# Heads transposed raw as one q|k tile and split afterwards, with a new order of the first window, in a fused attention and MoE kernel

**Profile.** How to read it: one execution, slowest core, us unless ns; L and a number is a source line. 1 busy time by engine, 2 the same in 40 slices (tenths; PEclk the granted TensorE clock), 3 DMA queues, 4 the chain that set the end, 5 groups by cost and what they waited for, 6 DMA issues and landing times.

```text
span 1075.8 us, 20729 instructions
## 1 busy us (share of the span) xinstructions
PE 1036.8 (96%) x6960; PEld 980.8 (91%) x6960; DVE 700.1 (65%) x1622; ACT 598.4 (56%) x1213; POOL 574.0 (53%) x844
## 2 busy tenths in 40 slices
PE   5888889999999999999999999999999999999998
PEld 4878788999999999999999999999998999889997
DVE  6777777777767777777777542546658665775542
ACT  6566666766666666667666433343455445554432
POOL 6566667756657657657566421234445443444342
PEclk9999999999999999999999999999999999999999
DMA  6324231212212131211211021242213512231201
GB/s 185 96 75 127 80 76 40 50 50 49 47 52 57 30 80 29 62 47 37 61 43 45 23 80 37 75 149 79 66 52 100 175 46 72 79 126 51 80 20 58
DMA packets 112007, 74.97 MB, mean 70 GB/s; under 512 B 64544, under 2 KB 96288, under 8 KB 111904
## 3 DMA queue, kind: packets, MB, share of 16 engines
q1 hardware_dynamic: 111904, 73.66, 24.7%
HBM read 55.05 MB, written 9.44 MB: 60 GB/s over the span
## 4 chain that ended last, share of the span: by engine, by line
PE 86%; DVE 6%; issue 3%; ACT 3%; POOL 1%; DMA 0%; SPq 0%; DVEq 0%; ACTq 0%; POOLq 0%
PE acc_ps L664 19%; PE tr_ps L731 15%; PE sc_ps L758 11%; PE acc_ps L676 9%; PE acc_ps L646 6%; PE sc_ps L593 6%; PE acc_ps L758 5%; PE tr_ps L607 5%; PE acc_ps L696 4%; PE acc_ps L622 3%; DVE prob L1066 1%; DVE neg_max L1052 1%; DVE uo_lo L1189 1%; PE acc_ps L631 1%; PE acc_ps L648 1%
## 5 line engine op out<-in xcount | busy, mean ns | idle before, releaser
L1303 POOL TENSOR_SCALAR prob<-prob,row_inv,p_add 128x576 f32<-128x576 f32 (+1 forms) x160 | 133.4, 834 | 130.6 <-DVE row_inv L1081 130.6
L1362 POOL TENSOR_TENSOR g_lo<-gate,g_hi 128x384 fp32r<-128x384 f32 x96 | 103.3, 1086 | 106.1 <-ACT g_hi L964 106.1
L664 PE MATMUL acc_ps<-x_hi,w_hi 128*128 128x288 f32 x512 | 156.2, 305 | 3.2 <-POOL x_lo L1349 3.2
L664 PE MATMUL acc_ps<-x_lo,w_hi 128*128 128x288 f32 x512 | 150.9, 295 | 0.0
L664 PE MATMUL acc_ps<-x_hi,w_lo 128*128 128x288 f32 x512 | 150.9, 295 | 0.0
L1066 DVE SCALAR_TENSOR_TENSOR prob<-sc_ps,thresh,prob 128x576 f32<-128x576 f32 (+1 forms) x160 | 129.4, 808 | 19.8 <-ACT prob L806 19.7
L958 ACT ACTIVATE gate<-h_sb 128x384 f32<-128x384 f32 x96 | 50.5, 526 | 163.1 <-DVE h_sb L1203 163.1
L1052 DVE TENSOR_REDUCE neg_max<-sc_ps 128x1 f32<-128x576 f32 (+1 forms) x160 | 119.9, 749 | 21.8 <-PE sc_ps L593 21.8
L1203 DVE TENSOR_TENSOR h_sb<-tr_ps,part_sb 128x384 f32<-128x384 f32 x96 | 53.2, 554 | 120.9 <-PE tr_ps L731 120.8
L818 ACT CAST pt_hi<-tr_ps 128x512 fp32r<-128x512 f32 (+1 forms) x160 | 87.4, 546 | 69.4 <-PE tr_ps L607 68.4
L806 ACT ACTIVATE prob<-sc_ps,neg_max 128x576 f32<-128x576 f32 (+1 forms) x160 | 119.2, 745 | 12.1 <-DVE neg_max L1052 10.3
(11 more groups left out here) (130 smaller groups left out, 2866.3 us busy)
## 6 DMA issues: line engine op xcount, KB each, us to landing
w_f<-in_moe_w_in_dram SPq DMA_DIRECT2D x48, 256.0 KB, 4.4
wo_f<-in_moe_w_out_dram SPq DMA_DIRECT2D x24, 512.0 KB, 3.7
k_st<-k_st SPq DMA_DIRECT2D x62, 144.0 KB, 2.5
u_dram<-u_sb SPq DMA_DIRECT2D x32, 144.0 KB, 1.7
out_dram<-o_sb SPq DMA_DIRECT2D x18, 256.0 KB, 2.4
qk_nat<-in_q_dram SPq DMA_DIRECT2D x32, 128.0 KB, 2.1
qk_nat<-in_k_dram SPq DMA_DIRECT2D x32, 128.0 KB, 2.4
v_raw<-in_v_dram SPq DMA_DIRECT2D x32, 128.0 KB, 2.2
```

The source lines that it names most:

```text
L664: last = nc.tensor.matmul(acc[:, 0:HALF], w[:, kt, m * P:(m + 1) * P], x[:, kt, cols], start=(kt == 0 and w is hi and x is x_hi), stop=(kt ...
L1303: nc.gpsimd.tensor_scalar(p, p, row_inv[0:m, s % 2:s % 2 + 1], p_add[0:m, :], ALU.mult, ALU.add).then_inc(normed, 1)
L1362: nc.gpsimd.tensor_tensor(g_lo[g % 2][:, quarter, :], gate[:, quarter, :], g_hi[g % 2][:, quarter, :].bitcast(F32), ALU.subtract).then_inc ...
```

**Old kernel.**

- median of 3 runs: 1078.27 us (1077.33 to 1078.38)
- the profiled execution: 1077.63 us, its span 1075.8 us
- PE busy: 1036.8 us, 96%
- DVE, ACT, POOL busy: 700.1, 598.4, 574.0 us (65%, 56%, 53%)
- chain that ended last: PE 86%, DVE 6%, issue 3%, ACT 3%, POOL 1%
- of it, transposes of q and k (L622): 3%
- k_st<-k_st copies: 62 of 144 KB, 2.5 us to landing

**Computes.**

```python
def _attn_ref(q, k, v, tau):                      # q, k, v: (4, 8, 576, 64)
    scale = 1.0 / np.sqrt(q.shape[-1])
    scores = scale * np.matmul(q, k.transpose(0, 1, 3, 2))
    thresh = np.max(scores, axis=-1, keepdims=True) - tau
    scores = np.where(scores >= thresh, scores, -1000000000.0)
    scores = scores - np.max(scores, axis=-1, keepdims=True)
    attn = np.exp(scores)
    attn = attn / (np.sum(attn, axis=-1, keepdims=True) + 1e-09)
    return np.matmul(attn, v)

def _moe_ref(x, w1, w2, w3, w_out):               # x: (2304, 512); d_ff = 1024
    a = x @ w1
    b = x @ w2
    h = a * b @ w3
    return h @ w_out

def _moe2_ref(x, w_in, w_out):                    # d_ff = 2048
    h = x @ w_in
    g = h * (1.0 / (1.0 + np.exp(-h)))
    return g @ w_out
...
x = attn_out.transpose(0, 2, 1, 3).reshape(B * S, H * D)
return _moe2_ref(_moe_ref(x, ...), ...)
```

**Patch.** q and k are loaded side by side into one tile of 128 columns and transposed raw: four transposes of 128 rows and one of 64 for each head (q lands in partitions 0 to 63, k in 64 to 127). ACT moves the result out with a scale per partition (1/8 for q, 1 for k), and then makes the high part of both in one copy, POOL the low part in one subtraction. Five DMA copies place the parts: k high twice, k low twice, q low once. For the first head, ACT, DVE and POOL do these copies. The job that was in two places of a head's slots (q in slot 0, k and the remainders in slot 1) is in slot 0 alone.

In window 0, w34 jobs are cut in halves of 12 matmuls put behind the rest of a slot, and accumulate in bank 1, which they share only with the second half of P times V and one w3t job; all other jobs there use bank 0. The first window has its own order on PE, in which the scores stand ahead of the transposition in slots with P times V and some of the jobs behind the scores. DVE takes four of the low-part subtractions of x from POOL.

```diff
-    W34_FIRST = 2
-    W34_AT = {}
-    w34_todo = [("w3t", 0, 0), ("w3t", 0, 1)]
+    W3T_AT, W34_AT = {}, {}
     for n in range(KF):
-        for e in range(2):
-            w34_todo += [("w34", n, e)] + ([("w3t", n + 1, e)] if n < KF - 1 else [])
-    for s in range(W34_FIRST, SLOTS):
-        if w34_todo and (s == 2 or s % NT != 2 or w34_todo[0][0] == "w3t"):
-            W34_AT[s] = w34_todo.pop(0)
-    assert not w34_todo
+        W3T_AT[5 * n + 1 if n > 0 else 2], W3T_AT[5 * n + 3] = ("w3t", n, 0), ("w3t", n, 1)
+    for n in range(2 * KF):
+        job = ("w34", n // 2, n % 2)
+        at_slot = 5 * (n // 2) + (3 if n % 2 == 0 else 5)
+        if n in (0, 2 * KF - 3, 2 * KF - 2, 2 * KF - 1):
+            W34_AT[{0: 4, 2 * KF - 3: 35, 2 * KF - 2: 38, 2 * KF - 1: 39}[n]] = (job, 0, KF)
+        else:
+            W34_AT[at_slot], W34_AT[at_slot + 1] = (job, 0, KF // 2), (job, KF // 2, KF)
     W2_REST = max(W34_AT) + 1
+    assert NT == 5 and KF == 8 and W2_REST == SLOTS
     SCALE = 1.0 / 8.0
...
     thr_add, _ = place("thr_add", [P, 1], F32)
+    qk_scale, _ = place("qk_scale", [P, 1], F32)
     den_add, _ = place("den_add", [P, 1], F32)
...
     v_raw, _ = place("v_raw", [P, NT, D], F32)
-    qk_nat, _ = place("qk_nat", [P, 2, NT, 2 * D], F32R)
-    qk_raw = qk_nat[:, :, :, :].bitcast(F32)
+    qk_nat, _ = place("qk_nat", [P, NT, 2 * D], F32)
+    qk_lo, _ = place("qk_lo", [P, S], F32R)
+    qk_raw = qk_lo[:, :].bitcast(F32)
     p_rem, _ = place("p_rem", [P, NT, 2 * REM], F32R)
...
     wo_landed, w3_landed = [sem(f"wo_landed{n}") for n in range(4)], sem("w3_landed")
-    k_swapped = [sem("k_swapped0"), sem("k_swapped1")]
+    scale_made, act_begun = sem("scale_made"), sem("act_begun")
+    k_hi_placed, qk_placed = sem("k_hi_placed"), [sem("qk_placed0"), sem("qk_placed1")]
     u_stored = [sem("u_stored0"), sem("u_stored1")]
...
             if s == -FIRST:
-                plan[s] += [("q", 0), ("k", 0), ("qk", 0)]
+                plan[s] += [("qk", 0), ("qkr", 0)]
             if t == 0 and (b < B - 1 or h + 1 < H):
-                plan[s] += [("q", h + 1)]
-            if t == 1 and s > 0 and (b < B - 1 or h + 1 < H):
-                plan[s] += [("k", h + 1), ("qk", h + 1)]
+                plan[s] += [("qk", h + 1), ("qkr", h + 1)]
             if t == 2 and h >= 1:
...
                 plan[s].append(todo.pop(0))
-            if b == 0 and s in W34_AT:
-                plan[s].append(W34_AT[s])
-            if t == 1 and len(plan[s]) > 2:
+            if b == 0 and s in W3T_AT:
+                plan[s].append(W3T_AT[s])
+            if t == 0 and len(plan[s]) > 2:
                 plan[s][1], plan[s][2] = plan[s][2], plan[s][1]
...
     TAIL = B
-    plans = {0: plan_window(0), LOOP: plan_window(1), B - 1: plan_window(B - 1)}
-    order = {key: [job for s in plan for job in plan[s]] for key, plan in plans.items()}
-    order[TAIL] = dense_jobs()
-    per_window = len(order[LOOP])
-    assert per_window % 2 == 0
-    before = {0: 0, LOOP: len(order[0])}
-    before[B - 1] = before[LOOP] + (B - 2) * per_window
-    before[TAIL] = before[B - 1] + len(order[B - 1])
-    place_of = {key: {job: n for n, job in enumerate(jobs)} for key, jobs in order.items()}
+    plans = {b: plan_window(b) for b in range(B)}
+    def w34_ends(s):
+        return W34_AT.get(s, (None, 0, 0))[2] == KF
+    def bank_order():
+        order = []
+        for s, jobs in plans[0].items():
+            for n, job in enumerate(jobs):
+                order.append((job, n % 2 if s < 0 else int(job in (("pv", job[1], 1), ("w3t", 0, 1)))))
+            if w34_ends(s):
+                order.append((W34_AT[s][0], 1))
+        yield 0, order
+        for b in range(1, B):
+            yield b, [(job, n % 2) for n, job in enumerate(job for jobs in plans[b].values() for job in jobs)]
+        yield TAIL, [(job, n % 2) for n, job in enumerate(dense_jobs())]
+    turns, used = {}, [0, 0]
+    for b_of, jobs_of in bank_order():
+        for job_of, bank_of in jobs_of:
+            used[bank_of] += 1
+            turns[b_of, job_of] = (bank_of, used[bank_of])
...
     def key_of(b):
-        return b if fixed(b) and (b in plans or b == TAIL) else LOOP
-    def turn(b, n):
-        key = key_of(b)
-        n += before[key]
-        return n % 2, n // 2 + 1 + ((b - LOOP) * (per_window // 2) if key == LOOP else 0)
+        return b
     def job_turn(b, job):
-        return turn(b, place_of[key_of(b)][job])
+        return turns[b, job]
...
     def head_jobs(h):
-        return [(kind, h) for kind in ("q", "k", "qk")]
+        return [(kind, h) for kind in ("qk", "qkr")]
...
     def sp_until(sp, *waits):
-        wait_aside(sp, (cleared, 2), *waits)
+        wait_aside(sp, (cleared, 1), *waits)
...
             head = one_head(src, g)
-            sp.dma_start(qk_raw[:, n, 0:FULL, D:2 * D],
+            cols = slice(n * D, (n + 1) * D)
+            sp.dma_start(qk_nat[:, 0:FULL, cols],
                          head[0:FULL * P].rearrange("(t p) d -> p t d", p=P)).then_inc(qk_landed[n], 16)
-            sp.dma_start(qk_raw[0:REM, n, FULL, D:2 * D], head[FULL * P:S]).then_inc(qk_landed[n], 16)
+            sp.dma_start(qk_nat[0:REM, FULL, cols], head[FULL * P:S]).then_inc(qk_landed[n], 16)
...
-    def sp_swap_k(sp, b, h):
+    def sp_place_hi(sp, b, h):
         odd = h % 2
-        sp_until(sp, *read(b, *head_jobs(h)))
-        sp.dma_start(k_st[0:D, odd, 1, :].bitcast(F32), k_st[D:P, odd, 0, :].bitcast(F32)).then_inc(k_swapped[odd], 16)
-        sp.dma_start(k_st[D:P, odd, 1, :].bitcast(F32), k_st[0:D, odd, 0, :].bitcast(F32)).then_inc(k_swapped[odd], 16)
+        sp_until(sp, (qk_hi_made, b * H + h + 1))
+        for to in (k_st[0:D, odd, 0, :], k_st[D:P, odd, 1, :]):
+            sp.dma_start(to.bitcast(F32), q_st[D:P, odd, 0:S].bitcast(F32)).then_inc(k_hi_placed, 16)
+    def sp_place_lo(sp, b, h):
+        odd = h % 2
+        sp_until(sp, (qk_lo_made, b * H + h + 1))
+        for to in (k_st[0:D, odd, 1, :], k_st[D:P, odd, 0, :]):
+            sp.dma_start(to.bitcast(F32), qk_lo[D:P, :].bitcast(F32)).then_inc(qk_placed[odd], 16)
+        sp_until(sp, (k_hi_placed, 32 * (b * H + h + 1)))
+        sp.dma_start(q_st[D:P, odd, 0:S].bitcast(F32), qk_lo[0:D, :].bitcast(F32)).then_inc(qk_placed[odd], 16)
...
-        sp.wait_ge(cleared, 2)
+        sp.wait_ge(cleared, 1)
         sp_load_qk(sp, 0)
...
                 continue
-            if key_of(b) == 0 and W34_AT.get(s - 1, ("",))[0] == "w3t":
-                _, i, e = W34_AT[s - 1]
+            if b == 0 and s - 1 in W3T_AT:
+                _, i, e = W3T_AT[s - 1]
                 if e == 1 and i < KF - 1:
...
                 sp.dma_start(w2_raw[:, KX - 1, FF // 2:FF], w2[(KX - 1) * P:KX * P, FF // 2:FF]).then_inc(w_landed[2 * KX], 16)
-            if t == 1 and s > 0 and head_there(b, h + 1):
+            if t == 0 and s >= 0 and head_there(b, h + 1):
                 if head_there(b, h + 2):
...
                     sp_load_qk(sp, b * H + h + 2)
-                sp_swap_k(sp, b, h + 1)
+                sp_place_hi(sp, b, h + 1)
+            if t == 1 and s >= 0 and head_there(b, h + 1):
+                sp_place_lo(sp, b, h + 1)
             if t == 2 and s > 0 and head_there(b, h + 1):
...
-            pe.wait_ge(k_swapped[odd], 32 * (b * (H // 2) + h // 2 + 1))
+            pe.wait_ge(k_hi_placed, 32 * (b * H + h + 1))
+            pe.wait_ge(qk_placed[odd], 48 * (b * (H // 2) + h // 2 + 1))
         since(pe, masked, b * SLOTS + s - 1)
...
         kind, i, m = (job + (0,))[:3]
-        if kind in ("q", "k"):
-            pe.wait_ge(qk_hi_made, 2 * (b * H + i) + 1 + (kind == "k"))
-            pe.wait_ge(qk_lo_made, 2 * (b * H + i) + 1 + (kind == "k"))
+        if kind == "qk":
+            for n in range(2):
+                pe.wait_ge(qk_landed[n], 32 * (b * H + i + 1))
             for t in range(FULL):
-                last = nc.tensor.transpose(acc[:, t * P:(t + 1) * P], qk_nat[:, "qk".index(kind), t, :].bitcast(F32), ident[:, :])
-        elif kind == "qk":
-            for n in range(2):
-                last = nc.tensor.transpose(acc[:, n * P:(n + 1) * P], qk_nat[:, n, FULL, :].bitcast(F32), ident[:, :])
+                last = nc.tensor.transpose(acc[:, t * P:(t + 1) * P], qk_nat[:, t, :], ident[:, :])
+        elif kind == "qkr":
+            last = nc.tensor.transpose(acc[:, 0:REM], qk_nat[0:REM, FULL, :], ident[0:REM, 0:REM])
         elif kind == "rem":
...
                 last = nc.tensor.transpose(acc[:, j * P:(j + 1) * P], w3_row[:, col:col + P], ident[:, :])
-        elif kind == "w34":
-            if i == 0 and m == 0:
+        last.then_inc(job_ready[bank], 1)
+    def pe_w34(pe, job, begin, end):
+        _, i, m = job
+        bank, n = job_turn(0, job)
+        acc = acc_ps[:, bank, :]
+        if begin == 0:
+            since(pe, bank_free[bank], n - 1)
+            if m == 0 and i == 0:
                 pe.wait_ge(wo_hi_made, 4)
```

(135 more changed lines are left out.)

**Outcome.** New time over old: 1.0127, so slower.

The changed kernel takes 1091.71 us (median of 4 runs, 1090.27 to 1092.93) against 1078.12 us before; the ratio is 1.0127, with a 95% interval of 1.0114 to 1.0140. The prediction was 1054 us, faster. The profiled execution has a span of 1091.1 us. In it PE is busy for 1045.1 us, 8.3 us more than before, although it runs 160 matmuls fewer (6800 against 6960).

A forecast was written before the change was run, and what follows sets the result against it. TensorE was taken to bound windows 1 to 3, busy 179.33 of 180 us. Gains of 13.5 us there, 3 us at the start and 8 us in the rest of window 0 sum to 24.5 us, giving 1054 us, range 1043 to 1064 us.

The forecast's parts named there:

- 8 us for w34 halves filling part of it and the transposes taken out: Rest of window 0: about 5 us of transposes leave, w34 halves fill some idle time and bank waits; 8 us gained together.
- The term for windows 1 to 3: Windows 1 to 3: TensorE work per head falls from 1.12 to 0.56 us, saving 13.5 us over 24 heads.
- The tail stays as it was: After the windows: the end of the kernel was forecast unchanged, with no gain or loss counted.
- The 3 us at the start: Start: the 5.6 us wait for POOL's split goes, the split and placing behind it give part back; 3 us gained.
- about one slot, 3.7 us, ahead: Each head: copies land in some 2.5 us, the last about one slot before the scores needing it; no wait counted.
- The way to the slow side that the prediction named: Late copies stop PE 1 us or more at 31 heads, window 0 loses 5 us to bank 0 waits: 1084 us.
- the size of the gain of the form inside the first window: Rest of window 0: about 5 us of eight heads' transposes go, counted within the 8 us there.

**Why the prediction was wrong.**

**The main cause is the new order of the first window, which was forecast to gain and costs 13.5 us.** With that order alone undone the kernel took 1078.21 us instead of 1091.71 us (12.6 us, when each is taken against the kernel before as timed beside it). The prediction had seen some 22 us of idle time in the first window and counted 8 us for w34 halves filling part of it and the transposes taken out. It asked how much work could be moved and not where the idle time would end up: in six heads of that window it is 14.8 us after the change and 15.1 us before, but 11.2 us of it now lie in one lump per head. By the traces the 10th head's first scores start 14.5 us later for the new order (190.4 us against 175.9 us). The new order makes three things:

- *One lump of idle time per head, and a slower clock after it.* In the fourth slot the transpositions follow those of the third slot at once, and the scores then wait 1.87 us for the mask, with the half w34 job that could fill the wait standing behind them. The mean granted clock is 0.91 instead of 1.00 from 60 to 100 us. Four of the six heads from the 3rd to the 8th have a fall to 1.2 GHz, and three of these take 19.9 us and the last 21.0 us, against 18.4 us for those without. With the half job put ahead of those scores the clock did not fall between 34 and 173 us, and the kernel took 1084.90 us, 6.8 us less, of which the trace puts 5.8 us into these six heads. As heads with the wait filled and heads with the wait but no fall both take 18.4 us, it is the clock that costs here, 1.5 us for each fall.
- *Work left for the seam, and two more falls.* 48 matmuls of w34 instead of 24 are still to come when the first scores of the 9th head start, and from there to the 10th head it takes 24.7 us, against 18.0 us with the old order. At 0.12 us each the 24 more matmuls are 2.9 us, and four transposes of w3 that came earlier in the old order 0.4 us. The rest, 3.4 us by this estimate, goes with two falls of 3.4 us at 1.2 GHz, where the old order has none, and with 0.7 us more of idle time. With the half job ahead there is one fall and the seam takes 23.7 us. No run leaves the work there and takes the falls away.
- *The rest, about 2 us*, is spread over the 3rd to 8th head: 117.5 us, less 5.9 us for the four falls, against 109.5 us with the old order and the same 288 matmuls of w34. Half of it lies in the 8th head, which takes 1.1 us longer than the others beyond its fall. No run takes it apart.

The Trainium skill, "TensorE: Matmul & The Clock Gate", section "HAM oscillation — how this bites in real kernels", describes a kernel whose waits between bursts of matmuls bring the clock down again and again. The trace agrees that such falls come again and again: six between 67 and 184 us, each behind or at a gap of 1.1 to 1.9 us, and none in the heads where the gap was filled. It differs in the waits: that section's case waits about 3 to 5 us for a DMA, and here 1.87 us for a mask made on VectorE were followed by a fall in five of seven places.

**The term for windows 1 to 3 was 13.5 us and measured nothing.** The prediction took 0.56 us per head off for five transposes fewer and one half as large, on the ground that PE is busy for 179.33 of 180 us. The windows take 422.0 us before, 422.2 us after, and 422.1 us with the form of q and k as the only change. The time between the scores of neighbouring tiles, as means over the 22 heads from the 10th on, tells where the 0.56 us went:

| between scores of tiles | before, us | after, us | difference |
|---|---|---|---|
| 1 and 2 | 4.52 | 4.52 | 0.00 |
| 2 and 3 (the remainder's transpose comes in) | 3.80 | 4.10 | +0.29 |
| 3 and 4 (k and the remainders go) | 2.58 | 2.10 | -0.47 |
| 4 and 5 (P times V) | 3.44 | 3.59 | +0.15 |
| 5 and the next head's 1 | 4.22 | 4.26 | +0.04 |

Two errors are in the estimate. First, the remainder was priced as 0.07 us, one of a row of transposes. It now stands by itself between two groups of matmuls, and costs 0.29 us with what it does to its neighbours. PE's timeline of the changed kernel:

```profile
309.80 0.29 PE L700 MATMUL acc_ps<-ab_hi,w_lo 128*128 128x288 f32 x1
310.02 0.27 PE L650 MATMUL acc_ps<-ident,qk_nat 64*128 64x64 f32 x1
310.22 0.80 PE L618 MATMUL sc_ps<-k_st,q_st 128*128 128x288 f32 x4
310.95 0.46 PE L632 MATMUL tr_ps<-ident,prob 64*128 64x64 f32 x4
311.25 0.22 PE L634 MATMUL tr_ps<-ident,p_rem 64*128 64x64 f32 x1
311.40 0.80 PE L618 MATMUL sc_ps<-k_st,q_st 128*128 128x288 f32 x4
312.04 0.60 PE L632 MATMUL tr_ps<-ident,prob 128*128 128x128 f32 x4
312.82 0.37 PE L670 MATMUL acc_ps<-pt_hi,v_st 128*128 128x288 f32 x1 [0.18 <-issue]
```

The single transpose (L650) starts 0.22 us after the matmul ahead of it, where matmuls follow each other in 0.13 us, holds the scores back for another 0.20 us, and the scores behind it take 0.73 us to the next start, where those of the next tile take 0.64 us.

Second, "PE is busy, so what leaves it is saved" was not true of the second slot of a head. In 10 of the 22 heads that slot has no dense job, and P times V comes soon after the remainder tile's transposition (L632 and L634 above), whose high and low part ACT and DVE have yet to make. DVE does the low part in this kernel here:

```profile
312.05 0.41 DVE L1157 TENSOR_TENSOR pt_lo<-tr_ps,pt_hi 128x256 fp32r<-128x256 f32 x1
```

Before, the six transposes of k and the remainders filled that time. Without them PE comes to P times V too early: the slot behind takes 3.88 us in place of 3.43 us in those heads. The idle time seen is only 0.18 us of the 0.45 us, since the profile still counts the engine as busy while the next start is already late; so a PE at 99% looked like one with no slack. With four needless transposes put into that slot the kernel took 1072.72 us against 1073.97 us without them, and the slot behind went from 3.88 to 3.47 us. The time was a wait that the old work covered. From the scores of tile 2 to those of tile 5, the 12 heads with a dense job in the second slot did win 0.22 us each; the 10 without one lost 0.21 us each, and nothing was left. That it is the low part which comes last is read from the trace (its end at 312.46 us, the first matmul at 312.82 us), and no run tells it from the high part.

**"The tail stays as it was" was wrong by 4 to 5 us, for a reason that the diff holds in one line.** The new tile of 32 bytes is placed ahead of the larger ones and moves them by 32 bytes. A pair of the second MoE (one of 24 groups of 78 matmuls) then takes 15.72 us instead of 15.50 us at the median, and the 22 intervals from the second pair on take 346.8 us together instead of 342.7 us: 4.1 of the 5.6 us by which the end got longer. The 32 bytes alone, in the kernel before, cost 3.8 us with the same 15.72 us; moved to the end in the changed kernel, they gave 4.3 us back, with 15.50 us.

The Trainium skill, "SBUF — State Buffer", section "Operand start alignment", gives the rule of what start addresses are allowed, a multiple of the element size, and says of it: "This is about legality, not speed". Both placements keep that rule, and the two runs above show a difference in speed.

**The 3 us at the start did not come.** The wait for POOL's split is gone, but the transposes now wait 5.0 us for k to land from DRAM, and the first scores 3.7 us for DVE, which makes the low part and two of the copies. The first scores start at 10.1 us instead of 9.7 us.

**The copies come later than was counted, and cost little.** The prediction had the last one land about one slot, 3.7 us, ahead of the scores that need it. From the 10th head on it lands 0.1 to 4.8 us ahead, 1.4 us at the median. The issue queue of the changed kernel at one of the latest, ahead of scores that start at 319.60 us:

```profile
312.01 0.52 SPq L435 DMA_DIRECT2D qk_nat<-in_k_dram  x1
312.63 1.36 SPq L451 DMA_DIRECT2D k_st<-q_st  x2
314.08 1.50 SPq L465 DMA_DIRECT2D u_dram<-u_sb  x1
315.68 1.10 SPq L458 DMA_DIRECT2D k_st<-qk_lo  x2
316.96 0.47 SPq L460 DMA_DIRECT2D q_st<-qk_lo  x1
```

The last copy is issued at 316.96 us and lands 2.56 us later, and the scores start 0.09 us after that. The copies wait in the queue behind loads and a store that take 0.5 to 1.5 us each. Of the 31 heads with such copies four start their scores that close behind the last one (the 2nd, 17th, 22nd and 29th); the last three of them lose 0.1 to 0.5 us each, and most others lose nothing (4.16 us for the interval at the median, 4.15 us before). The way to the slow side that the prediction named, 1 us lost to late copies at every head, did not happen. Nor do its terms give its 1084 us: 31 us on top of 1053.8 us are 1085 us, and with 5 us lost in the first window instead of 8 us gained 1098 us.

**What was right** is the size of the gain of the form inside the first window, for which the prediction counted about 5 us in eight heads: with the old order and the new form the first scores of the 10th head start at 175.9 us, and with the tile moved back as well at 177.5 us, instead of 181.0 us. Part of that is luck. Over the 3rd to 8th head the old order with the new form takes 5.8 us less than before, and PE's busy time is only 2.0 us less of it (98.2 us instead of 100.2 us); the rest is less waiting, of which the prediction said nothing for the form. The direction of the whole was wrong. The form alone, with old order and old addresses, is 4.4 us faster than the kernel before; the 32 bytes alone make that kernel 3.8 us slower; the two together measured 1.0 us slower, where their sum is 0.6 us faster; the new order on top costs 13.5 us.

**What to carry to other kernels.**

Before work is taken off a saturated engine, look slot by slot at what the next instruction needs from the other engines: work that covers their latency saves nothing when it goes, and a small operation between two kinds of instructions costs several times its share of a long row. When idle time is rearranged, ask where it will gather: here 15 us in many short gaps left the clock alone over six heads, and nearly the same sum, most of it in one gap of 1.9 us per head, came with four falls in them. Place a new small tile behind the large ones, and compare the duration of untouched matmuls between the two traces: if it has moved, an address has.

**What the runs showed of the hardware that was not expected.**

- Moving a block of SBUF tiles by 32 bytes changes the speed of matmuls that read from it and of others: from a mean of 336 to 339 ns for 384 columns, and from 389 to 392 ns to between 391 and 395 ns for 512, in all four kernels with the shift, and in none of the four without it. The 512 column matmuls read only tiles that did not move (g_hi, g_lo, woq), and why they are slower no run shows. The 288 column matmuls of windows 1 to 3 did not change (0.133 us from start to start, both ways).
- One transpose of 64 rows set between matmuls made its stretch 0.29 us longer, while one of 128 rows inside a row of transposes takes 0.11 us from start to start.
- A single wait of PE of 1.9 us can be enough for a fall to 1.2 GHz. Of the seven waits of 1.86 or 1.87 us ahead of the first scores of the 3rd to the 9th head, five were followed by 3.4 us at 1.2 GHz in the changed kernel, and five, not at the same heads, with the scale tile placed last; so was the one of 1.90 us with the form alone. PE had started again 0.2 to 1.5 us before each fall. After the other four, after one of 1.86 us with the half job ahead, and after one of 1.85 us before the change, none followed.
